# A dense layer by seven products: plain products for two chunks instead of one, the sums moved from GpSimd to VectorE, and ScalarE's first copy of a pair put ahead of a cosine

## The diff under test

Chunk 1 is computed by plain products too (`PLAIN = 2`), the seven products begin with chunk 2. The sums of weights are made by VectorE, at eight places spread over both plain chunks; GpSimd only stores them. Six pieces of w_in are loaded again for it. The sums of x are made by VectorE as well. The logits of chunk 0 are made within chunk 1. ScalarE's order in a pair changes. The product with a bank of its own keeps bank 7 until the last pair, and the turn of the gathered rows moves behind the last pair's first product.

```diff
+        PLAIN = 2
+        F0 = FB1 * PLAIN
-        PAIRED = NP * (NCH - 1)
+        PAIRED = NP * (NCH - PLAIN)
-        SUMMED = (5, 7, 9, 11, 16, 17, 18, 19)
-        SUM_AT = {3: 0, 5: 1, 7: 2, 9: 3, 10: 4, 11: 5, 12: 6, 13: 7}
+        SUMMED = (5, 9, 16, 17, 18, 19, 20, 21)
+        AGAIN = (0, 1, 2, 3, 5, 7)
+        ADDED_AT = {1: 0, 5: 1, 10: 2, 12: 3, 17: 4, 20: 5, 23: 6, 26: 7}
+        SPLIT_AT = {f + 1: m for f, m in ADDED_AT.items()}
+        FIRST_QUOTA = (0, 2, 2, 3, 2, 2, 3, 2, 2, 3, 2, 2, 3, 2, 2, 0)
...
-            return bank[7][:, 0:HALF] if N < PAIRED - NP else bank[1][:, HALF:]
+            return bank[7][:, 0:HALF] if N < PAIRED - 1 else bank[1][:, HALF:]
...
             def pair(N):                      # ScalarE
+                copy_part(N, 0)
                 make_cosine(a)
-                if p == 0 and N > 0:
-                    upper_x(c, 5)
-                copy_part(N, 0)
...
+            def add_weights(m):               # VectorE, was GpSimd
+
+                n = SUMMED[m]
+                if n >= PIECES:
+                    dve.wait_ge(dw_loaded[slot_of(n)], loads_of(n))
+                else:
+                    dve.wait_ge(dw_lo_made, n + 1)
+                q = [raw[:, slot_of(n), HALF * i:HALF * (i + 1)] for i in range(4)]
+                dve.tensor_tensor(q[3], q[2], q[3], ALU.add).then_inc(sum_step, 1)
+                dve.wait_ge(sum_step, 4 * m + 1)
+                dve.tensor_tensor(q[2], q[0], q[2], ALU.subtract).then_inc(sum_step, 1)
+                dve.wait_ge(sum_step, 4 * m + 2)
+                dve.tensor_tensor(q[0], q[3], q[0], ALU.subtract).then_inc(sum_step, 1)
+                dve.wait_ge(sum_step, 4 * m + 3)
+                dve.tensor_tensor(q[1], q[1], q[0], ALU.subtract).then_inc(sum_step, 1)
...
+            def plain_chunks():               # VectorE
+                for n in range(F0):
+                    c, f = n // FB1, n % FB1
+                    split_next = c + 1 < PLAIN and f == FB1 - 1
+                    quota = FIRST_QUOTA[f] if c > 0 else 0
...
+                    make_frac(n)
...
+                    some_logits(quota - quota // 2 * 2)
+                    make_g(n)
...
+                    some_logits(quota // 2)
+                    lower_g(n)
+                    some_logits(quota // 2)
+                    if 0 < n and n + 4 < PIECES:
+                        split_dense(n + 4)
+                    if n in SPLIT_AT:
+                        lower_sums(SPLIT_AT[n])
+                    if n in ADDED_AT:
+                        add_weights(ADDED_AT[n])
...
+                if p == 1 and c + 1 < NCH:    # VectorE, in pair(N)
+                    add_rows(c + 1, (0, 1))
...
                 if i == 5:                    # TensorE, in product(N, i)
-                    at_least(pe, quarter_made, 3 * N if N < PAIRED - NP else 3 * N + 1)
+                    at_least(pe, quarter_made, 3 * N if N < PAIRED - 1 else 3 * N + 1)
...
             def pair(N):                      # TensorE
-                n = FB1 + 2 * N - 3
+                n = F0 + 2 * N - 3
                 for i in range(PRODUCTS):
                     product(N, i)
                     down_rows(n + i // CT, i % CT)
+                    if N == PAIRED - 1 and i == 0:
+                        pe.wait_ge(quarter_made, 3 * N)
+                        turn_rows(0, FIRST_TURN)
                 down_rows(n + 1, CT - 1)
```

More of the change, by code:

```diff
@@ L181, in build_program @@
             frac = cosine = turns
-            g_sb = dump = sb("g_sb", [P, CH], where=a)
+            g_sb = sb("g_sb", [P, CH], where=a)
             with ExitStack() as b:
-                sum_hi = [sb(f"sum_hi{i}", [P, PIECE], F32R, where=b) for i in range(2)]
+                sum_hi = sb("sum_hi", [P, PIECE], F32R, where=b)
             h_sb = sb("h_sb", [P, 4, CH], where=a)
@@ L455, in hidden_bank, with slot_of, loads_of, x_count @@
         def hidden_bank(f):
-            return bank[6] if f in (2, FB1 - 1) else H_BANK[f % 2]
-        SUMMED = (5, 7, 9, 11, 16, 17, 18, 19)
-        SUM_AT = {3: 0, 5: 1, 7: 2, 9: 3, 10: 4, 11: 5, 12: 6, 13: 7}
+            return bank[6] if f in (2, F0 - 1) else H_BANK[f % 2]
+        SUMMED = (5, 9, 16, 17, 18, 19, 20, 21)
[3 more added lines that the diff above has]
+        FIRST_QUOTA = (0, 2, 2, 3, 2, 2, 3, 2, 2, 3, 2, 2, 3, 2, 2, 0)
         QUOTA = (0, 2, 6, 6, 6, 6, 6, 0)
-        LOGITS_BY = list(itertools.accumulate(QUOTA * (NCH - 1)))
+        LOGITS_BY = list(itertools.accumulate((CT * NE + QUOTA[0],) + (QUOTA * (NCH - PLAIN))[1:]))
         def raw_piece(n):
-            return ORDER[n] if n < PIECES else n - PIECES
-        def sums_of(j):
-            return j + 4 if j < 4 else j - 4
+            return ORDER[n] if n < PIECES else AGAIN[n - PIECES]
+        def slot_of(n):
+            return n % 4 if n < PIECES else (n - PIECES) % 3
+        def loads_of(n):
+            return 16 * sum(slot_of(i) == slot_of(n) for i in range(n + 1))
+        def sums_of(j):
+            return [raw_piece(n) for n in SUMMED].index(j)
+        def x_count(c, i):
+            return PLAIN * KD + PRODUCTS * (c - PLAIN) + i + 1
+        def h_of(n):
+            m = n - F0
+            return h_sb[:, 2 * (m // 2 % 2) + m % 2, :] if m >= 0 else hidden_bank(n)[:, :]
+        def g_of(n):
+            return h_of(n) if n >= F0 else g_sb[:, :]
+        def dump_of(c):
+            return h_sb[:, 3, :] if c == 0 else g_sb[:, :]
         def ring(w, s):
@@ L589, in load_dense @@
             def load_dense(j):
[L590 to L593, removed]
+                s = slot_of(j)
+                older = [i for i in range(j) if slot_of(i) == s]
+                if older and older[-1] in SUMMED:
+                    sp.wait_ge(sum_lo_made, SUMMED.index(older[-1]) + 1)
+                elif older:
+                    sp.wait_ge(dw_lo_made, older[-1] + 1)
+                sp.dma_start(raw[:, s, :], w_dense[:, raw_piece(j) * PIECE:(raw_piece(j) + 1) * PIECE]).then_inc(dw_loaded[s], 16)
             def store_pair(it, i):
@@ L665, in _ @@
             stage1_over(sp)
-            for j in (8, 9, 10, 11, 12, 13, 14, 16, 15, 17):
+            for j in range(8, PIECES):
                 load_dense(j)
             load_chunk(1)
-            for j in (18, 19):
+            for j in range(PIECES, PIECES + 3):
                 load_dense(j)
@@ L673, in _ @@
             sp.dma_start(bias_sb[:, :, :].rearrange("p m e -> p (m e)"), modality_bias.partition_broadcast(P)).then_inc(const_loaded, 16)
-            load_sums(1)
[L675 to L679, removed]
+            sp.wait_ge(dw_lo_made, PIECES)
+            load_gate_row(0)
+            load_gate_row(1)
+            load_chunk(2)
+            load_dense(PIECES + 3)
+            load_dense(PIECES + 4)
+            store_chunk(0)
+            load_gate_row(2)
+            load_dense(PIECES + 5)
+            for g in range(3, NE):
+                load_gate_row(g)
+            load_sums(0)
+            load_sums(1)
+            row = NE
             for N in range(PAIRED):
-                c, p = N // NP + 1, N % NP
+                c, p = N // NP + PLAIN, N % NP
                 if N + 2 < PAIRED:
                     load_sums(N + 2)
+                if p == 0 and c + 1 < NCH:
+                    load_chunk(c + 1)
                 if p == 1:
                     store_chunk(c - 1)
-                    if c + 1 < NCH:
-                        load_chunk(c + 1)
                 while row < NE * (NCH - 1) and LOGITS_BY[N] >= CT * (row - 1):
@@ L829, in _ @@
             numbers(by_expert[:, 3, :], [[1, NE]])
[L831 to L844, removed]
@@ L866, in add_last_rows @@
[L866 to L879, removed]
@@ L880, in _ @@
-            store_weights(6)
-            add_rows(1)
-            store_weights(7)
+                for i, x in enumerate((sum_hi, sum_lo)):
+                    pool.dma_start(sums_dram[raw_piece(SUMMED[m]), i], x[:, :].bitcast(F32)).then_inc(sum_stored[m % 2], 16)
+            store_weights(0)
+            pool.wait_ge(dw_lo_made, 12)
             pool.memset(empty_list, 8192.0).then_inc(list_emptied, 1)
@@ L886, in _ @@
                 pool.dma_start(list_dram[:, :].rearrange("(h p n) w -> h p (n w)", h=2, p=P)[half], empty_list).then_inc(list_filled, 16)
[L887 to L890, removed]
+            for m in range(1, len(SUMMED)):
+                store_weights(m)
             def list_tokens(batch, together=None):
@@ L1084, in any_block, with split_x @@
                 act.wait_ge(any_stored, 16 * n + 16)
-            def split_x(blocks=range(KD)):
-                act.wait_ge(x_loaded, 16)
+            def split_x(c, blocks=range(KD)):
+                act.wait_ge(x_loaded, 16 * c + 16)
+                at_least(act, hidden_done, FB1 * c)
                 for k in blocks:
@@ L1203, in copy_part @@
                 if N < 2:
-                    wait_sums_stored(act, 6 + N)
+                    wait_sums_stored(act, 7)
```

(86 more changed lines are left out.)

217 lines of the change are left out of this document (104 added, 113 removed).

## The computation

```python
def _moe_ref(x, w_in, w_out):            # x: 3072 x 512, w_in: 512 x 2048, w_out: 2048 x 512
    h = x @ w_in
    g = h * np.cos(h)
    return (g @ w_out).astype(np.float32)

def reference(...):
    x = attention(q, k, v)               # 32 heads, 768 positions, window 128 and 4 sinks
    x = _moe_ref(x, w_in, w_out)         # the part that the change touches
    return _moe2_ref(x, ...)             # logits = x @ w_gate + bias; top-1 of 8 experts
```

## The kernel as it stood

| | |
|---|---|
| median of 3 runs | 1074.59 us (1074.32 to 1074.69) |
| profiled execution | 1074.29 us, span 1072.4 us |
| PE (TensorE) busy | 1031.5 us, 96% |
| DVE (VectorE) busy | 726.4 us, 68% |
| ACT (ScalarE) busy | 569.3 us, 53% |
| POOL (GpSimd) busy | 353.3 us, 33% |
| share of PE in the chain that ended last | 76% |
| share of DVE in it | 10% |

### One profiled run, no edit

The page is one execution under the profiler, slowest core; times in us unless marked ns, Lnnn a source line. Parts: engine busy times, 40 slices in busy tenths (PEclk is TensorE's granted clock), DMA queues, the critical chain, the costliest instruction groups (busy, mean ns, idle before and its releaser), DMA issues.

```text
span 1072.4 us, 20787 instructions
## 1 busy us (share of the span) xinstructions
PE 1031.5 (96%) x6574; PEld 919.2 (86%) x6575; DVE 726.4 (68%) x1570; ACT 569.3 (53%) x1238; POOL 353.3 (33%) x442
## 2 busy tenths in 40 slices
PE   8999999999779999999999999999999999999997
PEld 7999999876668888898889888887989898899995
DVE  7899999776679878877886987876853222622223
ACT  6888888744454565575566457456542221522122
POOL 6888888433721001001000100340332222322222
PEclk9999999999989999999999999999999999999999
DMA  6777788426756345435344442442362111311100
GB/s 201 208 206 213 217 251 262 149 79 190 258 202 222 114 137 177 145 111 202 122 137 160 135 150 86 169 144 79 122 241 93 44 36 59 101 59 52 45 20 21
DMA packets 107050, 150.64 MB, mean 140 GB/s; under 512 B 13662, under 2 KB 82654, under 8 KB 106976
## 3 DMA queue, kind: packets, MB, share of 16 engines
q1 hardware_dynamic: 98192, 126.56, 37.1%
q0 software_dynamic: 8512, 22.79, 6.0%
q10 hardware_dynamic: 272, 0.39, 0.2%
HBM read 122.24 MB, written 30.08 MB: 142 GB/s over the span
## 4 chain that ended last, share of the span: by engine, by line
PE 76%; DVE 10%; ACT 4%; POOL 4%; issue 3%; DMA 2%; ACTq 0%; SPq 0%; POOLq 0%; DVEq 0%
PE twin L2318 14%; PE twin L2381 13%; PE twin L2396 12%; PE bank L2271 9%; PE twin L2271 8%; PE bank L2145 6%; PE bank L2124 2%; PE twin L2112 2%; PE twin L2111 2%; DVE g_sb L1647 2%; PE bank L2152 2%; PE bank L2318 2%; PE bank L2342 1%; DVE h_sb L1678 1%; ACT turns L1193 1%
## 5 line engine op out<-in xcount | busy, mean ns | idle before, releaser
L2381 PE MATMUL twin<-xg_both,w_hi 128*128 128x256 f32 x768 | 140.1, 282 | 1.9 <-issue 0.9
L1971 DVE SCALAR_TENSOR_TENSOR g_lo<-twin,g_hi 128x256 fp32r<-128x256 f32 x96 | 40.8, 425 | 145.1 <-ACT g_hi L1306 144.8
L2381 PEld LDWEIGHTS twin<-xg_both,w_hi 128*128 128x128 f32 x768 | 121.9, 188 | 8.7 <-issue 2.3
L1306 ACT ACTIVATE g_hi<-twin 128x256 fp32r<-128x256 f32 x96 | 36.9, 384 | 162.6 <-PE twin L2381 162.4
L1647 DVE CUSTOM_DVE_ANT_0 g_sb<-y_sb,raw 128x512 f32<-128x512 f32 x160 | 117.2, 733 | 6.0 <-DMA raw<-w_gate_rows 1.8
L2381 PE MATMUL twin<-xg_both,w_lo 128*128 128x256 f32 x384 | 107.2, 279 | 0.0
L2318 PEld LDWEIGHTS twin<-x_zone,w_hi 128*128 128x128 f32 x512 | 85.6, 188 | 22.7 <-DVE h_sb L1693 10.5
L2318 PE MATMUL twin<-x_zone,w_hi 128*128 128x256 f32 x512 | 98.5, 285 | 6.2 <-DVE h_sb L1693 4.4
L2318 PEld LDWEIGHTS twin<-raw_r,w_hi 128*128 128x128 f32 x480 | 82.6, 192 | 23.3 <-ACT h_sb L1208 6.7
L2318 PE MATMUL twin<-raw_r,w_hi 128*128 128x256 f32 x480 | 92.6, 286 | 9.9 <-DVE raw_r L1662 5.4
L1193 ACT ACTIVATE turns<-turns 128x512 f32<-128x512 f32 x96 | 60.5, 630 | 65.1 <-DVE turns L1667 41.5
(11 more groups left out here) (294 smaller groups left out, 2864.4 us busy)
## 6 DMA issues: line engine op xcount, KB each, us to landing
w_hi<-sums_scratch SPq DMA_DIRECT2D x39, 512.0 KB, 3.7
w_lo<-sums_scratch SPq DMA_DIRECT2D x39, 512.0 KB, 5.3
raw<-w_expert SPq DMA_DIRECT2D x24, 512.0 KB, 4.7
raw_q<-q_twice SPq DMA_DIRECT2D x31, 384.0 KB, 3.7
raw<-w_dense SPq DMA_DIRECT2D x20, 512.0 KB, 6.1
raw<-w_gate_rows SPq DMA_DIRECT2D x40, 256.0 KB, 5.0
raw_k<-k_twice SPq DMA_DIRECT2D x16, 448.0 KB, 3.8
raw_k<-k_twice SPq DMA_DIRECT2D x16, 416.0 KB, 4.7
```

Source lines behind the costliest of these rows:

```text
L1306: act.activation(h_hi[f % 4], EH_BANK[f % 2][:, 0:TT], ACT.Relu).then_inc(h_hi_made, 1)
L1971: dve.scalar_tensor_tensor(out=h_lo[f % 4], in0=EH_BANK[f % 2][:, 0:TT], scalar=0.0, in1=h_hi[f % 4].bitcast(F32), op0=ALU.max, op1=ALU.su ...
L2381: last = pe.matmul(EH_BANK[f % 2][:, 0:TT], a[:, w], b[:, k, :, :], start=x == 0, stop=x == 3 * KD - 1)
```

## A guess before measuring

TensorE was taken to set the dense part's pace. From 1074.6 us the sum took 8, 4 and 5 and added 5.2, 3.5, 2 and 1: about 1069 us, range 1062 to 1076.

## Timing with the edit

The edit saved 1.6% of the run time.

| | median | runs |
|---|---|---|
| before | 1074.53 us | 1074.32 to 1074.69, 4 runs |
| changed | 1057.48 us | 1057.11 to 1057.9, 4 runs |

The ratio is 0.9841, with a 95% interval of 0.9824 to 0.9859: 17 us faster.

A forecast was written before the change was run, and what follows sets the result against it.

The forecast's parts named there:

- At a chunk's start TensorE waits 1.3 us for ScalarE's first copy, which stands behind a cosine; 4 us.: Chunk starts in the dense part: four such waits of TensorE go, taking 4 us off the time.
- The rows' additions (the sums of x) on VectorE cost 1 us.: Later chunks: making the rows' additions on VectorE adds 1 us together.
- The stop goes, 8 us; the plain chunk costs 5.2, VectorE 3.5, the change of x 2: Chunks 0 to 2: idle stop and half clock save 8 us; plain products, VectorE stalls and x change add 5.2, 3.5, 2.
- VectorE has 90 to 94 us to do in 89.6 us.: Plain chunk 1: VectorE's blocks, logits, sums and x splitting exceed TensorE's 89.6 us, costing 3 to 4 us of stalls.
- The last chunk gives back 5 us.: Last chunk: a separate bank until the last pair ends six TensorE waits, 4.3 us; with restarts some 5 us return.
- The strongest way to the other side, VectorE as the bound of both plain chunks: VectorE delays hidden blocks by 10 us, last chunk returns only 1 or 2: 1079 us; slower given 0.13.

## Looking back

### Why the prediction was wrong

The direction was right, the size was not: 5.5 us of gain were forecast, 17.1 us measured. The runs give this path from one kernel to the other (the kernel before took 1074.3 us in this series):

| step | us | difference |
|---|---|---|
| before | 1074.3 | |
| sums of x made by VectorE | 1068.1 | -6.2 |
| own product's bank kept until the last pair | 1064.5 | -3.6 |
| second plain chunk, sums of weights made by VectorE, and what goes with them | 1055.8 | -8.7 |
| ScalarE's first copy ahead of the cosine | 1057.5 | +1.7 |

Each step of the path is one difference; in another order they are worth other amounts (the bank 3.6 to 6.4 us, the early copy 1.7 to 4.1 us).

**The main cause is the work taken from GpSimd.** Two runs show it. With the sums of weights given back to GpSimd and all else as changed, the kernel took 1063.9 us, 6.4 us more. With the sums of x given back to it, it took 1062.7 us, 5.2 us more. GpSimd is slow at them (four additions of quarters of w_in with their hand-overs take 3.7 us, and 1.8 us on VectorE), ScalarE waits in its queue for the result, and beside GpSimd VectorE's own operations last longer. How much each of the three costs was not measured apart. The timeline of the kernel before shows the last at every chunk, GpSimd first, then VectorE:

```profile
419.47 1.61 POOL L861 TENSOR_TENSOR xg<-x_raw 128x512 f32<-128x512 f32 x1 [32.19 <-DMA x_raw<-xT_scratch]
421.16 1.63 POOL L863 TENSOR_TENSOR xg<-x_raw,xg 128x512 f32<-128x512 f32 x1
422.75 1.75 POOL L864 TENSOR_TENSOR x_raw<-x_raw 128x512 f32<-128x512 f32 x1
```

```profile
420.18 1.46 DVE L1647 CUSTOM_DVE_ANT_0 g_sb<-y_sb,raw 128x512 f32<-128x512 f32 x1
...
421.68 1.66 DVE L1647 CUSTOM_DVE_ANT_0 g_sb<-y_sb,raw 128x512 f32<-128x512 f32 x1
...
423.27 1.77 DVE L1667 SCALAR_TENSOR_TENSOR turns<-whole,turns 128x512 f32<-128x512 f32 x1
```

Three operations of 0.69 us take 4.9 us together, while GpSimd makes three additions, and TensorE then waits 1.33 us at 426.03 us. (The change also loads x one pair earlier. With the earlier load kept and the additions given back to GpSimd the 5.2 us are lost, so in the changed kernel it is the engine that brings them; the load alone was not tried.)

Point by point, by the steps of the prediction:

- *"At a chunk's start TensorE waits 1.3 us for ScalarE's first copy, which stands behind a cosine; 4 us."* This step failed in its cause. The waits of 1.33 us are three and stand at 426.0, 512.5 and 598.9 us, in the fourth pair of a chunk, not at its start, and behind GpSimd's additions, above. The profile named ScalarE because its copy came last; its cosine had itself waited 3.3 us for VectorE. Putting the copy ahead alone made the kernel before 3.9 us slower, and taking that move back in the changed kernel made it 1.7 us faster. Moving the sums of x to VectorE alone took the waits of chunks 2 to 4 away and 6.2 us with them.
- *"The rows' additions (the sums of x) on VectorE cost 1 us."* The sign was wrong: they bring 6.2 us in the kernel before and 5.2 us in the changed one. I counted what VectorE gets to do and not what GpSimd stops doing to it.
- *"The stop goes, 8 us; the plain chunk costs 5.2, VectorE 3.5, the change of x 2"* (the stop is TensorE's idle time between chunk 0 and chunk 1 with the half clock behind it): 2.7 us of cost in all. It was 8.7 us of gain. In the profile TensorE gets from its first hidden block to the first product of chunk 2 in 177.9 us instead of 188.3. Of these 10.4 us, 6.4 are won in chunk 0 (93.7 to 87.3 us), for which the prediction had no term at all, and 4.0 in chunk 1 with the stop (94.6 to 90.6). The first three pairs of chunk 2 give 1.9 us back (33.6 us instead of 31.7), which leaves 8.5. The pieces for chunk 1 were right for TensorE: 90.6 us are 89.6 us of plain products and 1.0 us of stalls, and the stop with its half clock is gone. The change to seven products cost the 1.9 us just named, as forecast; with it the stalls were 2.9 us where the sum had 5.5.
- The missing term, chunk 0. This is the step that failed by most: the sum took from the sums of weights only the stop behind chunk 0 and put what they cost inside it at nothing. With GpSimd's additions of weights merely left out of the kernel before, chunk 0 ended 6.1 us and its seven-product chunk started 7.6 us earlier. The longest wait of TensorE in chunk 0, 4.5 us, shows how: GpSimd begins four additions at 266.50 us, ScalarE stands idle until they are made, and its cosine, VectorE's g_sb and TensorE's next hidden block come behind:

```profile
266.50 0.75 POOL L839 TENSOR_TENSOR raw<-raw 128x256 f32<-128x256 f32 x1
...
268.80 0.72 POOL L844 TENSOR_TENSOR raw<-raw 128x256 f32<-128x256 f32 x1
```

```profile
269.56 1.06 ACT L1159 ACTIVATE w_hi<-raw 128x1024 fp32r<-128x1024 f32 x1 [6.38 <-POOL raw L844]
```

```profile
271.91 0.50 PE L2221 MATMUL twin<-x_hi,w_hi 128*128 128x512 f32 x1 [4.50 <-DVE g_sb L1681]
```

  GpSimd did not begin sooner: ahead of the additions in its queue stand the stores of the sum before, whose lower half VectorE makes until 265.1 us. And the wait costs more than its length: in the stretch from 273 to 275 us the granted clock is 0.50, and the matmuls start 0.43 us apart instead of 0.23, about 1.5 us lost.
- *"VectorE has 90 to 94 us to do in 89.6 us."* It did 71.5 us in 90.6. I took 2.6 to 2.9 us a block from chunk 0, where a block has four steps and GpSimd's company makes 0.845 us of g_lo's 0.69; in chunk 1 a block has three steps of 0.69, 2.1 us. A logit, too, took 0.77 us and not 0.83. The worry itself was not idle. With 16 additions more in that chunk (9.8 us by their starts) the kernel got 6.6 us slower, and with 32 (19.5 us) 15.1 us, so only 3 to 4 us of the 19 idle ones are room. In most of the rest VectorE waits for ScalarE within a block's chain (9.8 us ahead of g_sb, 5.6 ahead of turns).
- *"The last chunk gives back 5 us."* Right in its mechanism (a shared bank makes TensorE wait for VectorE's additions) and near in its size. The bank gives 3.6 us in the kernel before, 4.0 us in the changed one with the copy behind the cosine and 6.4 us with the copy ahead of it. The copy's place and the shared bank hurt each other: with both, a pair takes 11.5 us instead of 11.4.
- *The strongest way to the other side, VectorE as the bound of both plain chunks:* it didn't happen. TensorE's waits for VectorE's g_sb in the plain chunks fell from 7.1 us in one plain chunk to 3.5 us in two.

The best version found is the changed kernel with the copy left behind the cosine, 1055.8 us. Attempts to clear the waits left in chunk 0 by moving sums later gave 1061.3 to 1068.6 us: none of the three arrangements found room behind them.

What stays open: of the 8.7 us of the third step, about 6.4 us are the engine of the sums of weights (runs of 4.3 to 7.6 us over the changed kernel, and measured with the early copy); the remaining 2 us or so for the second plain chunk (the stop gone against 5.2 us of products) are a difference of runs from different groups, not clear of their noise, and were not measured by themselves. And why the early copy costs 1.7 and 3.9 us was seen only as longer waits for VectorE's additions, not taken apart.

### What to carry to other kernels

When work leaves GpSimd, look in the timeline at what VectorE's instructions last beside it, against the same instructions alone: here up to 1.8 us against 0.69 us, a gain that no count of the work that is moved shows. A wait is named after the engine that came last; before a price is put on moving that engine's instruction, look at the microseconds before it in the chain. A stretch that the change is not meant for can hold the largest term: here it was chunk 0. And idle time of a helper engine is not room for work: of 19 idle us only 3 to 4 could be filled.

### What the runs showed of the hardware

- Beside a GpSimd addition of 128x512 fp32 values, a VectorE operation of 128x512 with both inputs in SBUF took 1.00 to 1.77 us instead of 0.69 us when it began within the addition, and kept its 0.69 us when it began ahead of it (at 419.24 us, with GpSimd's at 419.47). Beside the same additions, one that reads PSUM kept its 0.41 us (128x256) or 0.68 us (128x512 copy).
- Two inputs are not needed for it: beside GpSimd's additions the TENSOR_SCALAR that makes whole from turns, one input and one output in SBUF, took 0.96 us (at 276.76 and 289.93 us of the kernel before) and 1.50 us (at 302.94 us) instead of 0.42 us.
- GpSimd's addition of 128x256 fp32 values took 0.74 us where VectorE did nothing with two SBUF inputs, and 1.07 us beside a 128x512 VectorE operation that had them; on VectorE it took 0.42 us.
- After 5.4 us without a matmul TensorE's granted clock was 0.50 for the next 5.3 us, the lower of its two levels (1.2 GHz). After the 4.5 us in chunk 0 it was 0.50 from 273 to 275 us as well. In the changed kernel, which has no such stops, it was 1.00 throughout both plain chunks.
